# Three attention chunks without a look-ahead, later constants, and a weight stream cut into finer pieces, in a fused attention and mixture-of-experts kernel

## What was changed

At the start, `small` is cut in two: ScalarE's queue fetches only the columns from `C_KT` on (the scales of keys and state), and the identities and ones follow on SyncE's queue behind `qtab`; phi comes in two transfers in place of four, ahead of the second half of row 1. The scores of chunks 2 and 3 are made in their own steps, and those of chunk 4 inside step 3; from step 4 on all is as before. VectorE stores the states of chunks 1 and 2 ahead of the next chunk's masking. In the stream, 13 w1 pieces in place of 15 go between the rows, two follow the last row, and the last comes in two halves. Four more w2 tiles come in halves, each issued when the part of a ring buffer under it (queries and keys, or keys and values) is no longer read.

```diff
-        W2_PIECED = {(1, 1), (2, 0)}
+        W2_PIECED = {(0, 0), (0, 1), (1, 1), (2, 0), (2, 1), (3, 0)}
...
             sp.dma_start(qtab[:], qtab_d).then_inc(qtab_in, 16)
+            sp.dma_start(small[:, 0:C_KT], small_d[:, 0:C_KT]).then_inc(const_in, 16)
+            for c in range(2):
+                sp.dma_start(phis[64 * c:64 * c + 64].rearrange("p (j k) s -> p j k s", j=2),
+                             phi[:, 2 * c:2 * c + 2, :].rearrange("(j p) k s -> p j k s", j=2)).then_inc(phi_in, 16)
             sp.dma_start(ring[1][:, 1024:QKV], qkv[1][:, 1024:QKV]).then_inc(kv_in[1], 16)
-            for j in range(2):
-                for c in range(2):
-                    sp.dma_start(phis[64 * c:64 * c + 64, 2 * j:2 * j + 2, :],
-                                 phi[64 * j:64 * j + 64, 2 * c:2 * c + 2, :]).then_inc(phi_in, 16)
             load(2)
             load(3)
             for g in range(RING, TILES):
                 load(g)
-                for i in range(((g - 4) * 15 + 19) // 20, ((g - 3) * 15 + 19) // 20):
+                for i in range((g - 4) * 13 // 20, (g - 3) * 13 // 20):
                     load_w1(i)
-            sp.wait_ge(statesum_done, 5 * B - 2)
-            load_w1(15)
+            load_w1(13)
+            load_w1(14)
+            def queries_used(g):
+                b, c = divmod(g, CH)
+                sp.wait_ge(scores_ready, 2 * g + 2)
+                sp.wait_ge(qd_ready, 5 * b + c)
+
+            def load_w1_half(k):
+                sp.dma_start(w1a[:, E - 1, k], w1[E - 1][:, k]).then_inc(w1_in[E // 2 - 1], 16)
...
+            queries_used(TILES - 4)
+            load_w1_half(2)
+            sp.wait_ge(statesum_done, 5 * B - 2)
+            load_w1_half(3)
+            queries_used(TILES - 3)
+            load_piece(0, 0, 0)
+            sp.wait_ge(slin_done, B - 1)
+            load_piece(2, 1, 0)
             sp.wait_ge(statesum_done, 5 * B - 1)
-            load_w2(0, 0)
+            load_piece(0, 0, 1)
+            queries_used(TILES - 2)
+            load_piece(0, 1, 0)
             sp.wait_ge(statesum_done, 5 * B)
-            load_w2(0, 1)
+            load_piece(0, 1, 1)
             load_piece(1, 1, 0)
+            queries_used(TILES - 1)
+            load_piece(3, 0, 0)
             sp.wait_ge(probs_ready, 2 * TILES)
             load_piece(2, 0, 1)
             sp.wait_ge(yT_done, TILES)
-            load_w2(3, 0)
             load_piece(1, 1, 1)
             load_w2(1, 0)
+            load_piece(3, 0, 1)
             sp.wait_ge(l_done, TILES - 1)
             sp.wait_ge(xpose_done, TILES)
             load_piece(2, 0, 0)
             sp.wait_ge(slin_done, U)
-            load_w2(2, 1)
+            load_piece(2, 1, 1)
...
                 b, c = divmod(g, CH)
-                if g > 1:
+                if g > 3:
                     scores(g + 1)
+                if 1 < g < 4:
+                    scores(g)
                 if c > 0:
                     y_from_state(g)
                 if g == 1:
-                    pe.wait_ge(small_in, 16)
-                    pe.wait_ge(phi_in, 64)
+                    pe.wait_ge(const_in, 16)
+                    pe.wait_ge(phi_in, 32)
...
-                if g == 1:
-                    scores(2)
+                if g == 3:
+                    scores(4)
                 y_from_chunk(g)
...
-                pe.wait_ge(w1_in[g], 64)
+                pe.wait_ge(w1_in[g], 80 if g == E // 2 - 1 else 64)
...
-            act.dma_start(small[:], small_d).then_inc(small_in, 16)
+            act.dma_start(small[:, C_KT:C_ALL], small_d[:, C_KT:C_ALL]).then_inc(small_in, 16)
...
-                if g == 0:
-                    store_state(0)
+                if g < 3:
+                    store_state(g)
                 if g + 1 < TILES:
                     probabilities(g + 1)
...
-                if c < CH - 1 and g > 0:
+                if c < CH - 1 and g > 2:
                     store_state(g)
```

More of the change, by code:

```diff
@@ L185, in build @@
         small_in = sem("small_in")
+        const_in = sem("const_in")
         qtab_in = sem("qtab_in")
@@ L1156, in running_max @@
             def running_max(b):
+                if b == 0:
+                    dve.wait_ge(const_in, 16)
                 dve.wait_ge(tmaxT_done, b + 1)
```

## The computation

```python
# attention: B, H, S, DH = 4, 8, 768, 64
gamma = 1.0 - 2.0 ** (-5.0 - np.arange(H))
for t in range(S):
    state = gamma * state + einsum('bhd,bhe->bhde', k[:, :, t], v[:, :, t])
    y[:, :, t] = scale * einsum('bhd,bhde->bhe', q[:, :, t], state)
x = y as [3072 tokens, 512]
# soft mixture: phi [512, 32], w1 [8, 512, 1024], w2 [8, 1024, 512], 4 slots an expert
logits = x @ phi
d = softmax(logits over tokens); c = softmax(logits over slots)
slot_input = d.T @ x
slot_out[e] = relu(slot_input[e] @ w1[e]) @ w2[e]
x = c @ slot_out
# feed-forward: w_in [512, 2048], w_out [2048, 512]
h = x @ w_in
out = (h * sigmoid(1.702 * h)) @ w_out
```

## The kernel as it stood

| what | value |
|---|---|
| median of 3 runs | 445.61 us (444.92 to 446.48) |
| profiled execution, its own time | 444.94 us |
| its span in the trace | 443.1 us |
| TensorE matmul busy | 431.6 us (97%) |
| VectorE, ScalarE, GpSimd busy | 247.5, 215.6, 248.7 us |
| read from HBM | 67.16 MB |
| chain that ended last | PE 82%, DMA 9%, DVE 6%, SyncE's queue 2% |

### One profiled run, no edit

The page is one execution under the profiler, slowest core; times in us unless marked ns, Lnnn a source line. Parts: engine busy times, 40 slices in busy tenths (PEclk is TensorE's granted clock), DMA queues, the critical chain, the costliest instruction groups (busy, mean ns, idle before and its releaser), DMA issues.

```text
span 443.1 us, 10518 instructions
## 1 busy us (share of the span) xinstructions
PE 431.6 (97%) x4336; PEld 375.3 (85%) x4336; DVE 247.5 (56%) x442; ACT 215.6 (49%) x428; POOL 248.7 (56%) x316
## 2 busy tenths in 40 slices
PE   8899998999999999999999999999999999999995
PEld 8688886887733266787899999999999999999995
DVE  1435545546561067899474646464646464656563
ACT  1234343343323057776566565656565656565651
POOL 2544434253010004997588686868686868686860
PEclk9999999999999999999999999999999999999999
DMA  8999999998999996000010101010101010101011
GB/s 295 408 414 405 408 388 419 361 420 319 336 422 424 415 413 245 1 24 24 12 39 1 47 3 49 1 47 2 49 1 47 2 49 1 48 1 49 2 49 48
DMA packets 15200, 74.14 MB, mean 167 GB/s; under 512 B 1968, under 2 KB 2096, under 8 KB 8496
## 3 DMA queue, kind: packets, MB, share of 16 engines
q1 hardware_dynamic: 15008, 73.21, 41.4%
q10 hardware_dynamic: 144, 0.25, 0.2%
HBM read 67.16 MB, written 6.29 MB: 166 GB/s over the span
## 4 chain that ended last, share of the span: by engine, by line
PE 82%; DMA 9%; DVE 6%; SPq 2%; ACT 1%; issue 0%; DVEq 0%
PE bank L886 45%; PE bank L493 5%; PE bank L790 5%; DMA ring<-in_qkv_dram 5%; PE bank L521 5%; DMA w<-in_w_dram 4%; PE bank L812 3%; PE bank L546 3%; PE bank L871 3%; PE bank L507 2%; PE bank L694 2%; DVE glo L1332 2%; DVE wtlo L1327 2%; PE bank L536 2%; PE bank L555 2%; PE bank L644 1%
## 5 line engine op out<-in xcount | busy, mean ns | idle before, releaser
L1048 ACT ACTIVATE z<-bank 128x512 f32<-128x512 f32 x95 | 56.8, 598 | 97.0 <-PE bank L790 97.0
L946 ACT ACTIVATE ghi<-z 128x512 fp32r<-128x512 f32 (+2 forms) x177 | 93.5, 573 | 3.2 <-POOL z L465 2.5
L886 PE MATMUL bank<-wthi,glo 128*128 128x256 f32 x320 | 90.6, 283 | 0.0
L886 PE MATMUL bank<-wtlo,ghi 128*128 128x256 f32 x320 | 90.6, 283 | 0.0
L886 PE MATMUL bank<-wthi,ghi 128*128 128x256 f32 x320 | 90.6, 283 | 0.0
L1345 DVE TENSOR_TENSOR glo<-z,ghi 128x384 fp32r<-128x384 f32 x80 | 47.3, 591 | 77.1 <-POOL z L465 77.1
L462 POOL TENSOR_TENSOR z<-z 128x256 f32<-128x256 f32 x80 | 85.8, 1073 | 6.3
L886 PE MATMUL bank<-whi,ghi 128*128 128x256 f32 x240 | 67.9, 283 | 0.0
L886 PE MATMUL bank<-wlo,ghi 128*128 128x256 f32 x240 | 67.9, 283 | 0.0
L886 PE MATMUL bank<-whi,glo 128*128 128x256 f32 x240 | 67.9, 283 | 0.0
L460 POOL TENSOR_TENSOR z<-z 128x128 f32<-128x128 f32 x80 | 41.6, 520 | 46.5 <-ACT z L1048 45.6
(11 more groups left out here) (155 smaller groups left out, 711.7 us busy)
## 6 DMA issues: line engine op xcount, KB each, us to landing
ring<-in_qkv_dram SPq DMA_DIRECT2D x18, 1024.0 KB, 7.4
w1a<-in_w_dram SPq DMA_DIRECT2D x16, 1024.0 KB, 9.5
w<-in_w_dram SPq DMA_DIRECT2D x14, 1024.0 KB, 10.3
out_dram<-ot SPq DMA_DIRECT2D x24, 256.0 KB, 2.3
ring<-in_qkv_dram SPq DMA_DIRECT2D x8, 512.0 KB, 6.9
win<-in_w_in_dram SPq DMA_DIRECT2D x4, 1024.0 KB, 15.6
wraw<-in_w_out_dram SPq DMA_DIRECT2D x8, 512.0 KB, 16.9
w<-in_w_dram SPq DMA_DIRECT2D x4, 512.0 KB, 9.0
```

What stands on the lines that cost most here:

```text
L886: last = pe.matmul(to, left, right, start=(opens and f == 0 and i == 0), stop=(f == HP - 1 and i == 2), skip_group_check=True)
L946: return nc.scalar.activation(dst, src, ACT.Copy)
L1048: nc.scalar.activation(z[n % 4][:, 0:4, :].rearrange("p a t -> p (a t)"), bank[:, 0, :], ACT.Gelu_apprx_sigmoid).then_inc(gated, 1)
```

## Forecast, written ahead of the run

Up to the end of w2, TensorE's steps and the stream bound the kernel: TensorE about 3.2 us earlier, the stream 2.8 us less what gates leave idle. Counted as 2.4 us, this gave 443.2 us, between 441.0 and 445.3.

## Timing with the edit

The kernel now needs 0.52% more time.

The changed kernel takes 447.74 us (447.12 to 448.30) where the kernel before takes 445.38 us: slower, ratio 1.0052, 95% interval 1.0030 to 1.0074. The profiled executions are 448.30 us with a span of 446.5 us, and 444.94 us with 443.1 us before, so the two traces stand 3.4 us apart, 1.0 us more than the medians.

A forecast was written before the change was run, and what follows sets the result against it.

The forecast's parts named there:

- the stream decides: At the last w2, already 0.7 us late, the stream sets the time; TensorE's gain beyond the stream's becomes waiting there.
- two w1 pieces and the halves fill the gap at the end: Behind the last row, these loads fill the two weak slices (319 and 336 GB/s), worth 2.05 MB.
- the last row comes some 3 us earlier: The stream carries 2.1 MB less before the last row, which comes some 3 us earlier: 1.3 MB less time.
- 1.7 us are gained at the start: Scores of chunks 2 and 3, made in their own steps, ask for rows about a step later, when landed: about 1.7 us.
- 1.5 us of waits at scores in the middle vanish with a lower load: With 0.65 w1 piece per step, not 0.75, load falls from 0.423 to 0.399 MB/us; the remaining 1.5 us should go.
- The way to the other side: Delayed w1 pieces and smaller pieces idle the stream mid-kernel; last w2 lands 2 us later, 447.5 us; slower had 0.08.

## Afterwards

### Why the prediction was wrong

The forecast was 443.2 us, 2.4 us less than before; measured were 447.74 us, 2.4 us more. The main cause of the slowdown is the spacing of w1. A row is one chunk's queries, keys and values (1 MB), loaded into a ring of four buffers. With 13 in place of 15 pieces of w1 between these rows, the one queue that feeds everything had handed out nothing more when it came to some of the longest waits for a buffer: the rate in three windows of 4 us fell to 201, 223 and 305 GB/s, where the kernel before had 416, 416 and 397. With the old spacing put back and all else of the change kept, the kernel took 444.05 us (0.9962 of the kernel before, interval 0.9933 to 0.9991) in place of 447.74; with the new spacing alone in the kernel before, 448.54 us (1.0054, interval 1.0014 to 1.0094). A part of the loss comes by way of TensorE's clock, which fell in the waits for w2 that the late stream caused: kept up by idle matmuls, the kernel took 446.36 us. Fewer pieces, but one behind each row that precedes a long wait, were not run.

- **That the stream decides** was right. TensorE's wait for the last expert's w2 went from 0.7 to 2.1 us, and the end moved with the landing of the last tile, 154.12 to 156.41 us.
- **That two w1 pieces and the halves fill the gap at the end** (2.05 MB forecast) was nearly right. From 100 to 116 us the kernel moved 6.48 MB, before 4.82 MB: 1.66 MB won. The new spacing alone, without the halves, fills it as well.
- **That the last row comes some 3 us earlier**, worth 1.3 MB of stream, is the step that failed. The forecast sent 2.1 MB less ahead of that row and counted 1.3 MB of it as no loss, because TensorE, freed of 1.7 us of waits at the start and 1.5 us in the middle, would free the buffers sooner. The row's first half was issued at 98.42 us, before at 98.32. So what was held back in the middle stayed held back: the stream was 2.35 MB behind at 100 us, where 2.1 less 1.3 had left 0.8; it won 1.66 MB by 116 us and was 0.65 MB behind at 156 us. In place of 1.2 MB ahead it was 0.65 MB behind. At 0.42 MB/us that is 1.55 us of the last tile's 2.29; the other 0.74 us are not explained by the bytes moved, and no run settles them.
- **That 1.7 us are gained at the start**, because the scores of chunks 2 and 3 ask for their rows a step later, was half right. The scores of chunk 5 came 0.94 us earlier (26.36 in place of 27.30), and those of chunk 3 waited no more. But row 2 let the scores of its chunk begin at 16.13 and not at 14.90 us, so it still held TensorE for 1.06 us. In the four traces with the new order of transfers at the start, the scores of chunk 2 start at 16.13 to 16.57 us; in the two with the old order, at 14.90 and 14.94. The order at the start was not run by itself. 208 KB of `small`, which came by ScalarE's queue before, now go through SyncE's ahead of row 2; at 420 GB/s that is an estimated 0.5 us of the 1.2, and the rest is open. With the look-ahead and the order of the state stores put back on top of it the wait grew to 2.21 us and the kernel to 450.11 us.
- **That 1.5 us of waits at scores in the middle vanish with a lower load** was wrong. Waits at scores were 3.3 us before and 2.8 us after in all; without those of the start, 1.5 and 1.7 us, the latter ended at 93.93 us (1.24) and 98.87 us (0.49). TensorE came to w1 at 124.20 us, before at 123.55, where 3.2 us less were forecast. The row whose scores begin at 93.93 was issued at 85.11, with one row and one w1 piece issued in the 4.5 us before it, and still took 8.8 us. So the lower average load did not make this row land soon enough; why it takes that long, no run shows.
- **The clock had no term.** TensorE waited 0.81 and 1.32 us for the last two tiles, and the granted clock then fell to 0.57 in the window from 156 to 160 us, that is to the lower level, 1.2 GHz, for most of it. The eight matmuls took 1.94 in place of 1.06 us. With idle matmuls through those waits the clock stayed at 1.00, what follows w2 began 1.1 us sooner (0.23 us of it since the tile came sooner), and the kernel took 446.36 us: by the medians 1.4 of the 2.4 us were gone. The Trainium skill, "TensorE: Matmul & The Clock Gate", section "What's actually happening", says that the clock gate goes by how busy TensorE has been recently; this trace agrees.

The way to the other side that the prediction named, w1 pieces put off and a stream idle in the middle that is not made up by the end, so that the last w2 lands 2 us later and the kernel takes 447.5 us, is what happened (2.29 us later); it was held too unlikely, with 0.08 for slower. The smaller pieces, which it blamed as well, are not the cause: they are still in the kernel of 444.05 us. And that its time came so near is in part luck, since it had no term for the clock. What is left of the change is worth having: with the old spacing it gains 1.3 us (444.05 against 445.36 us in the same comparison), and in that trace TensorE waits for no w2.

The Trainium skill, "DMA: Bandwidth & Descriptors", section "Anatomy of one DMA — SWDGE (gpsimd) path", says that DMA engines do not wait on semaphores: a wait happens on the issuing sequencer, before the dispatch. The trace, of loads that SyncE issues, agrees: after the row issued at 20.92 us the queue issued nothing until 26.35 us, and the rate fell to 201 GB/s.

### What to carry to other kernels

Where one in-order queue feeds loads that wait for buffers and loads that wait for nothing, the second kind is what keeps the stream busy during the first kind's waits: take it out least of all from ahead of the longest waits, and count bytes moved by a common time, not the average rate. Do not credit a faster consumer to the stream before a trace shows that the buffers come free earlier. A load that now sets the end costs twice if the waits it makes also drop TensorE's clock; idle matmuls through those waits give that second part back.

### What was not expected of the hardware

A row of 1 MB took 8.8 us from issue to use with the stream at 371 to 416 GB/s meanwhile, against 2.5 us at 420 GB/s for its own bytes; it is no exception, the median from issue to landing of whole rows is 7.4 us in the kernel before and 7.8 us after. In the changed kernel with the look-ahead put back, one wait of 2.21 us near the start was followed by a granted clock of 0.67 in the window from 16 to 20 us, and 16 matmuls that take 1.09 us took 1.98. Shorter single waits left the clock at 1.00: one of 1.40 us for row 2 in the changed kernel with the old spacing of w1, and one of 1.33 us for the last w2 in the kernel before with the new spacing alone (0.19 us a little ahead of it). In the changed kernel 0.81 and 1.32 us, with 1.06 us of matmuls between them, were followed by 0.57. TensorE also lost single gaps of 0.47 us (at 42 us, in the changed kernel) and 0.67 us (at 57 us, in the changed kernel with the old spacing), for which the profile names no releaser; they have no explanation here.
